# Moving the attention scores of a fused attention and mixture-of-experts kernel to another slot than the attention values

**Profile.** The page is one execution under the profiler, slowest core; times in us unless marked ns, Lnnn a source line. Parts: engine busy times, 40 slices in busy tenths (PEclk is TensorE's granted clock), DMA queues, the critical chain, the costliest instruction groups (busy, mean ns, idle before and its releaser), DMA issues. The chain is left out here.

```text
span 1000.3 us, 18621 instructions
## 1 busy us (share of the span) xinstructions
PE 980.6 (98%) x7173; PEld 894.1 (89%) x7173; DVE 441.0 (44%) x1207; ACT 368.6 (37%) x906; POOL 337.0 (34%) x317
## 2 busy tenths in 40 slices
PE   7999999999999999999999999999999999999994
PEld 6999899999999999999999899898998989898983
DVE  4663454453535445353445535444434344444410
ACT  5553343424333343332344423333424233343410
POOL 3781023021201212120112324563827273745211
PEclk9999999999999999999999999999999999999997
DMA  6664235243334424330234242772736464564312
GB/s 214 213 191 127 87 120 148 66 138 107 117 95 129 125 60 132 107 104 18 103 106 138 43 137 45 188 167 72 160 76 149 105 149 111 140 133 111 57 18 35
DMA packets 82970, 113.55 MB, mean 114 GB/s; under 512 B 19264, under 2 KB 45888, under 8 KB 82880
## 3 DMA queue, kind: packets, MB, share of 16 engines
q1 hardware_dynamic: 69104, 84.76, 28.2%
q0 software_dynamic: 13344, 27.05, 14.1%
q10 hardware_dynamic: 432, 0.52, 0.2%
HBM read 83.52 MB, written 28.77 MB: 112 GB/s over the span
## 5 line engine op out<-in xcount | busy, mean ns | idle before, releaser
L897 PEld LDWEIGHTS bank<-xr,wr 128*128 128x128 f32 x2592 | 324.8, 191 | 9.6 <-issue 0.8
L897 PE MATMUL bank<-xr,wr 128*128 128x256 f32 x2592 | 327.6, 283 | 0.4 <-issue 0.4
L998 PE MATMUL bank<-wr 128*128 128x256 f32 (+1 forms) x1536 | 223.8, 307 | 0.6 <-DVE wr L1575 0.4
L998 PEld LDWEIGHTS bank<-wr 128*128 128x128 f32 x1536 | 221.3, 190 | 2.1 <-DVE wr L1575 0.7
L718 POOL DMA_INDIRECT arena<-x_rows,shared x120 | 130.9, 1091 | 143.6 <-DVE v_nat L1562 95.3
L914 PE MATMUL bank<-wr,hr 128*128 128x512 f32 x648 | 172.3, 401 | 0.0
L1446 DVE SCALAR_TENSOR_TENSOR arena<-arena,bank 128x256 f32<-128x256 f32 x108 | 45.5, 421 | 201.9 <-ACT arena L1184 201.7
L1014 PE MATMUL bank<-wr 128*128 128x512 f32 (+1 forms) x576 | 133.2, 391 | 0.0
L914 PEld LDWEIGHTS bank<-wr,hr 128*128 128x128 f32 x648 | 114.4, 189 | 20.8 <-issue 0.2
L1184 ACT ACTIVATE arena<-bank 128x256 f32<-128x256 f32 x108 | 41.4, 383 | 246.9 <-PE bank L897 246.8
L1014 PEld LDWEIGHTS bank<-wr 128*128 128x128 f32 (+1 forms) x576 | 105.0, 184 | 24.6
(11 more groups left out here) (143 smaller groups left out, 742.1 us busy)
## 6 DMA issues: line engine op xcount, KB each, us to landing
arena<-moe_w SPq DMA_DIRECT2D x40, 512.0 KB, 4.4
arena<-moe_w SPq DMA_DIRECT2D x96, 128.0 KB, 4.8
p_rows<-arena SPq DMA_DIRECT2D x28, 256.0 KB, 2.8
v_nat<-p_rows SPq DMA_DIRECT2D x112, 64.0 KB
arena<-gv SPq DMA_DIRECT2D x12, 512.0 KB, 4.2
out<-zeros POOLq DMA_DIRECT2D x20, 256.0 KB, 4.3
x_rows<-arena SPq DMA_DIRECT2D x9, 512.0 KB, 4.4
arena<-v SPq DMA_DIRECT2D x34, 128.0 KB, 4.0
```

The costliest lines, as they stand in the source:

```text
L897: mm = pe.matmul(o, gv_w[:, f, w, kk], xr[:, g % 2, x, kk], start=(m + kk + n == 0), stop=(kk == KC - 1 and n == 2), skip_group_check=True)
L998: mm = pe.matmul(ps_h[u % 2][:, 0:n], w1_r[e % 2][:, a, kk, f * P:(f + 1) * P], xT[p][:, b, kk, 0:n], start=(kk + x == 0), stop=(kk == KC ...
```

**Starting point.**

| | before |
|---|---|
| median of 3 runs | 1001.47 us (1000.8 to 1001.99) |
| the profiled execution | 1001.99 us |
| its span in the profile | 1000.3 us |
| PE busy | 980.6 us (98%), 7173 matmuls |
| DVE, ACT, POOL busy | 441.0, 368.6, 337.0 us |
| mean granted clock of TensorE | 0.992 |

**Computes.**

```python
# q, k, v: (4, 8, 576, 64); x of the two layers: (2304, 512); all float32
scores = where(0 <= i - j < 64, (q @ k.T) / sqrt(64), -1e9)
x = softmax(scores) @ v                                    # -> (2304, 512)
x = (sigmoid(x @ w_gate) * (x @ w_val)) @ w_out            # d_ff = 1536
noisy = x @ r_gate + log1p(exp(x @ r_noise)) * noise       # (2304, 8)
top2, weights = two largest of noisy, softmax over the two
out = sum over e in top2 of weight_e * (relu(x @ w1[e]) @ w2[e])   # F = 1024
```

**Modification.** In the steady state, where s = 3n + offset, `scores` and `mask_max` of a block go from offset -21 to -20, `exps` from -19 to -18, `sums` and `scale` from -18 to -17. The send out goes from -17 to -16; the loads back, `turn_squares`, `values` and `x_low` stay. Scores fell in the same slot as the values of the third block before, and now fall in the slot after them. Blocks 10 and 11 get their scores one and two slots earlier. `take_back` takes its slot from the table of the sums instead of its own, and the K and Q loads go one slot later. `router_parts` goes from f = 6, ahead of scores and values, to f = 5, behind them in the text.

```diff
--- before.py
+++ after.py
@@ -38,11 +38,10 @@
     OPEN = 4
     WARM = 6
 
-    S_LATE = {5: 0, 6: 2, 7: 4, 8: 6, 9: 9, 10: 13, 11: 16, 12: 17}
+    S_LATE = {5: 0, 6: 2, 7: 4, 8: 6, 9: 9, 10: 12, 11: 14, 12: 17}
     E_LATE = {5: 1, 6: 3, 7: 5, 8: 8, 9: 11, 10: 13, 11: 16}
     SUM_LATE = {4: 0, 5: 2, 6: 4, 7: 6, 8: 9, 9: 12, 10: 14, 11: 17}
     P_LATE = {4: 1, 5: 3, 6: 5, 7: 7, 8: 12, 9: 15}
-    T_LATE = {8: 11, 9: 14, 10: 16, 11: 19}
     PV_LATE = {4: 2, 5: 4, 6: 6, 7: 8, 8: 13, 9: 16}
     X_LATE = {4: 3, 5: 5, 6: 7, 7: 10, 8: 14, 9: 17}
 
@@ -558,11 +557,11 @@
             load_q(3)
             load_weights(3)
             for s in range(LAST + 2):
-                if (n := stage(s, -15, T_LATE)) is not None and n >= SQUARE:
+                if (n := stage(s - 2, -17, SUM_LATE)) is not None and n >= SQUARE:
                     take_back(n)
-                if (n := stage(s - 1, -18, SUM_LATE)) is not None and n >= SQUARE:
+                if (n := stage(s - 1, -17, SUM_LATE)) is not None and n >= SQUARE:
                     send_out(n)
-                t = K_LATE[s] if s in K_LATE else at_slot(s, 6, -24, TT)
+                t = K_LATE[s] if s in K_LATE else at_slot(s, 6, -23, TT)
                 if t is not None and (s in K_LATE or t > 6):
                     load_k(t)
                     load_q(t)
@@ -740,7 +739,7 @@
             split_out(0)
             split_out(1)
             for s in range(LAST):
-                if (n := stage(s, -18, SUM_LATE)) is not None:
+                if (n := stage(s, -17, SUM_LATE)) is not None:
                     scale(n)
                 if (f := at_slot(s, 1, -SPLIT_AHEAD, FC)) is not None:
                     split_out(f)
@@ -1047,10 +1046,7 @@
                 g, f = divmod(s, FC)
                 if 0 <= s < LAST:
                     gate_val(g, f)
-
-                if 1 <= g <= BACK and f == 6:
-                    router_parts(g - 1)
-                if (n := stage(s, -21, S_LATE)) is not None:
+                if (n := stage(s, -20, S_LATE)) is not None:
                     scores(n)
                 if (n := stage(s, -13, P_LATE)) is not None and n < SQUARE:
                     turn_p(n)
@@ -1058,6 +1054,8 @@
                     values(n)
                 if g >= 2 and f == 0:
                     rank_rows(g - 2)
+                if 1 <= g <= BACK and f == 5:
+                    router_parts(g - 1)
                 if 1 <= g <= BACK and f == 7:
                     add_parts(g - 1)
                 if s == LAST - 10:
@@ -1313,7 +1311,7 @@
                 if s >= LAST - 2:
                     high(0, KC + 2 * (s - (LAST - 2)))
                     high(0, KC + 2 * (s - (LAST - 2)) + 1)
-                if (n := stage(s, -19, E_LATE)) is not None:
+                if (n := stage(s, -18, E_LATE)) is not None:
                     exps(n)
                 if (w := at_slot(s, 1, -SPLIT_AHEAD, FC)) is not None:
                     split_high(w)
```

**Outcome.** Slower: a run takes 0.6% more time than it did.

The changed kernel takes 1007.95 us (1006.02 to 1008.7, 6 runs) where the kernel before takes 1001.75 (1000.8 to 1002.85, 6 runs) beside it: ratio 1.006, 95% interval 1.0047 to 1.0073. It is slower by 6.2 us, inside the predicted range of 1004.6 to 1009.2.

What follows compares the result with a forecast made beforehand. The prediction took TensorE's own list of matmuls to bound the kernel. Its terms, +5.0, +1.4 and -0.4 us, summed to +6.0 us, 1007.5; it stated 1007.3 us, range 1004.6 to 1009.2.

Steps and rivals of the forecast that it cites:

- TensorE sets the length of the slot, other engines do not: In the loop, a slot is as long as TensorE's own list; moved exps, sums and sends matter only if TensorE waits.
- 25 split pairs at 0.20 us, +5.0 us: On TensorE, blocks 10, 11 and 13 to 35: splitting scores from values pays leaving and re-entering large matmuls twice, +5.0 us.
- Seven router parts at 0.20 us, +1.4 us: Router parts in a slot of their own add an estimated 0.76 us instead of 0.56, seven times, +1.4 us.
- Added parts beside scores, -0.4 us: Add_parts now share a slot with scores in six groups and save a part of the passage, an estimated -0.4 us.
- New waits would hold off, narrowly: Router parts come sooner after VectorE's turn back: about 1.5 us left, moved masks take 0.9; it should hold.
- The sum of +6.0 us: On TensorE, split pairs +5.0, router parts +1.4 and add_parts -0.4 us together give +6.0 us, 1007.5 us.
- The strongest way to the other side: Slots with both hide short stalls; spreading work removes more than passages cost, near 999 us; chance 0.05 for over 0.2% faster.

**Why the prediction was right.**

The change made the kernel 6.2 us slower (1001.75 to 1007.95 us), and the main cause is that scores and values no longer stand side by side on TensorE, whose matmuls set the length of every slot. In the kernel before they shared a slot between two blocks of large matmuls; after, each goes alone between large blocks. With the scores and masks moved alone the kernel took 1007.18 us against 1001.46, ratio 1.0055, and the loop grew by 5.76 of its 6.83 us. With the scores left in their slot and only issued behind the output matmuls, it took 1007.59, ratio 1.0062: adjacency is the cause, not the slot.

- **TensorE sets the length of the slot, other engines do not.** Right. TensorE idled for 0.10 us in the whole loop, before and after. With the change kept and the scores and masks alone put back, which leaves the new dates of exps, sums, sends and loads, the kernel took 1002.92 us against 1001.46, and the loop was 1.21 us longer.
- **25 split pairs at 0.20 us, +5.0 us.** Scores and values that are split each enter and leave the large matmuls, and I had priced that at 0.20 us from the lengths of single slots. It was right in kind and count, small in size: 5.76 us, 0.23 each. The prediction laid it to small matmuls; the runs show that it is narrow tiles that pay it, and small matmuls with full tiles hardly do. I had read the price off one pair with 64x64 score tiles and 128x64 value tiles. Three of the 25 pairs have a value block that starts a sequence and uses 64x64 tiles, as the scores beside it do; they cost 0.33 to 0.37 us each, the other 22 cost 0.19 to 0.23. Here is one such pair in the kernel before, in the timeline of TensorE:

```profile
99.32 3.03 PE L897 MATMUL bank<-xr,wr 128*128 128x256 f32 x24
102.28 0.67 PE L839 MATMUL bank<-arena 64*64 64x128 f32 x16
102.78 0.64 PE L878 MATMUL bank<-arena 64*64 64x64 f32 x16
103.35 1.65 PE L914 MATMUL bank<-wr,hr 128*128 128x512 f32 x6
104.84 0.40 PE L897 MATMUL bank<-xr,wr 128*128 128x256 f32 x2
```

  With one tile shape in both groups the values start 0.50 us after the scores, and the slot takes 5.52 us; with another shape it is 0.59 to 0.60 us. Apart, this pair costs 0.36 us more.
- **Seven router parts at 0.20 us, +1.4 us.** Six, at 0.20 each: a slot with them alone takes 5.03 us, 0.77 over a plain one, where they added 0.56 to a slot with both. The seventh, in the first group, shares its new slot with the scores of block 12. With the change kept and the scores alone put back, the loop was 1.21 us longer than before.
- **Added parts beside scores, -0.4 us.** Wrong by all of it. They add 0.44 us to a slot with scores (5.49 against 5.05) and 0.43 alone. Their weights are a full 128x128 tile, and the gate and value block ahead of them takes 2.87 us, as in a plain slot: they had entered free already, and there was nothing to share.
- **New waits would hold off, narrowly.** Right: the router parts need a transpose on VectorE, and it ended 0.84 to 3.20 us ahead of them where it had been 5.7 us or more. I had foreseen about 0.6 us.
- **The sum of +6.0 us.** The loop grew by 6.83 and the time by 6.2 (4.7 to 7.3 by the interval of the ratio). The two larger misses point the same way: 0.8 us too little for the pairs and 0.4 us saved on the added parts that was not saved. The router parts took 0.2 less than I had put them at, and the two moves together cost 0.14 less than one by one, as beside values alone the router parts had added 0.59 and not 0.56. So the sum (1007.5 us as added up, 1007.3 as stated) was 0.8 us short of the loop's growth, and that the time agrees with it to 0.2 us is partly luck.
- **The strongest way to the other side, that short hidden stalls would vanish.** It did not come: slots with values alone take 5.07 or 5.08 us and slots with scores alone 5.06 or 5.07, before and after, and plain slots 4.25 to 4.26. If the slots with both held hidden stalls, moving the scores out gave none back: each pair came out longer.

Why the passage between large matmuls and narrow tiles costs what it does is shown as far as the trace goes. With matmuls of zeros added to plain slots, the blocks on both sides of 64x64 tiles grew by 0.20 us together, and those around full tiles by 0.06. At a change to a narrow tile, and back, the first weight load (PEld) starts at most 0.01 us ahead of its matmul. Where the output matmuls or small full tiles follow the gate and value block it starts 0.12 us ahead, under the matmul before; where the output matmuls follow small full tiles, 0.03 us. It is the change of shape that takes this lead away and not the narrow tile: in the pair of one shape above, the load of the values (L878) starts 0.11 us ahead of its matmul, and the load of the output matmuls (L914), back at full tiles, does not:

```profile
102.67 0.61 PEld L878 LDWEIGHTS bank<-arena 64*64 64x64 f32 x16
102.78 0.64 PE L878 MATMUL bank<-arena 64*64 64x64 f32 x16
...
103.34 0.30 PEld L914 LDWEIGHTS bank<-wr,hr 128*128 128x128 f32 x2
103.35 0.50 PE L914 MATMUL bank<-wr,hr 128*128 128x512 f32 x1
```

The Trainium skill, TensorEngine Tiling (Array Packing), Key Properties, says that changing the tiling mode, not merely the tile, drains TensorE. These rows agree, with about 0.1 us at each change of shape and none of it between groups of one shape. The Trainium skill, TensorE: Matmul & The Clock Gate, section "Step-by-step: what each phase is for", says that a weight load is pulled ahead of matmuls under way when the row groups do not conflict or when it targets the background weight buffer. The leads of 0.03 to 0.12 us between groups of one shape are such loads; behind a change of shape to or from narrow tiles there is at most 0.01 us of lead. No run here tells a drain of the array from a load that may not go ahead.

**What to carry to other kernels.**

Where the matmul engine is never idle and the moved work doesn't make it wait, look at what stands next to what on it: compare the lengths of slots with one kind, with the other, with both and with none, and count the slots of each. Keep small matmuls with narrow tiles together, those of one tile shape next to each other. For small matmuls with full tiles the place matters less: the added parts cost 0.44 us beside scores and 0.43 alone, though the rank matmuls cost 0.05 behind the values and 0.16 alone. When a block is moved, look also at what it hid: with the values taken from ahead of the rank matmuls, such a slot came out 0.35 us longer for a wait on VectorE.

**What the runs showed of the hardware.**

- Going from 128x128 tiles to narrower ones and back cost about 0.1 us each way at the full clock (gate and value blocks of 2.96 instead of 2.87 us, output blocks of 1.49 instead of 1.39), although busy time stayed at 100%. It shows only in the starts of neighbouring groups.
- A pair of small groups with equal tile shapes saved a further 0.15 us of its slot (5.52 against 5.67), 0.10 of it between the starts of the two groups (0.50 against 0.59 to 0.60), which I had not expected.
- Where the tile shape changed to or from a narrow one, the first weight load of a group started 0.00 to 0.01 us ahead of its matmul. Where it stayed, the load started earlier: 0.11 us ahead in the pair of 64x64 groups, 0.12 us behind the gate and value block, 0.03 us from small full tiles to the output matmuls, which cost 0.06 us there.
- The start of the loop varied by 2.6 us between two profiled executions with the same instructions ahead of it. In one, TensorE waited 3.1 us for a load of keys and then ran at half clock for 3.4 us; in the other it waited 2.0 us and stayed at the full clock. The length of the wait alone does not decide it: in the profiled execution of the kernel with the values behind the scores it waited 2.1 us, and the granted clock from 9 to 12 us was 0.50.
